# Orders of work in the first unit's heads, a buffer for v, the places of the W1 splits, and a signal for y

**Profiler page.** How to read it: one execution, slowest core, us unless ns; L and a number is a source line. 1 busy time by engine, 2 the same in 40 slices (tenths; PEclk the granted TensorE clock), 3 DMA queues, 4 the chain that set the end, 5 groups by cost and what they waited for, 6 DMA issues and landing times.

```text
span 1240.3 us, 20261 instructions
## 1 busy us (share of the span) xinstructions
PE 1179.8 (95%) x7320; PEld 1082.4 (87%) x7320; DVE 600.0 (48%) x1377; ACT 569.6 (46%) x1163; POOL 527.6 (43%) x584
## 2 busy tenths in 40 slices
PE   5778799999999998999999999999999999999998
PEld 2345588889999998999899999999999999999998
DVE  8967576766666655666666634421211212112111
ACT  6977566665556555555655545422212222122212
POOL 2036467766565656777777722111111111111111
PEclk9999999999999999999999999999999999999999
DMA  5888465344434434444554253300100000000000
GB/s 166 260 264 227 122 176 180 101 126 121 116 114 136 118 107 123 131 138 133 156 139 136 82 179 128 103 26 3 50 1 26 26 26 26 1 26 1 26 1 26
DMA packets 80067, 125.46 MB, mean 101 GB/s; under 512 B 19424, under 2 KB 42976, under 8 KB 79968
## 3 DMA queue, kind: packets, MB, share of 16 engines
q1 hardware_dynamic: 79968, 124.17, 34.0%
HBM read 104.07 MB, written 20.05 MB: 100 GB/s over the span
## 4 chain that ended last, share of the span: by engine, by line
PE 79%; DVE 10%; issue 4%; ACT 3%; POOL 2%; DMA 1%; SPq 1%; DVEq 0%; POOLq 0%; ACTq 0%
PE ps_y L1448 13%; PE ps_s L1541 12%; PE ps_y L1552 12%; PE ps_h L1429 12%; PE ps_h L1541 6%; PE ps_pt L1541 6%; PE ps_pt L1400 5%; PE ps_s L1347 4%; DVE feat L1060 4%; PE ps_pt L1366 4%; DVE prob L1093 1%; DVE wbuf L1052 1%; PE ps_pt L1429 1%; DVE wbuf L1109 1%; DVE g_b L1126 1%
## 5 line engine op out<-in xcount | busy, mean ns | idle before, releaser
L723 POOL TENSOR_TENSOR fr<-tanh_b,fr 128x384 fp32r<-128x384 f32 x72 | 73.1, 1015 | 378.0 <-ACT fr L990 378.0
L1448 PE MATMUL ps_y<-fr,wbuf 128*128 128x384 f32 x1152 | 226.3, 337 | 6.2 <-POOL fr L671 6.2
L1429 PE MATMUL ps_h<-fr,wbuf 128*128 128x384 f32 x1056 | 207.0, 340 | 0.5 <-DVE g_b L1126 0.4
L1448 PEld LDWEIGHTS ps_y<-fr,wbuf 128*128 128x128 f32 x1152 | 198.6, 188 | 7.1 <-POOL fr L671 7.1
L666 POOL TENSOR_SCALAR prob<-prob,rowinv 128x576 f32<-128x576 f32 (+1 forms) x160 | 129.8, 812 | 163.5 <-DVE rowinv L1104 148.5
L1429 PEld LDWEIGHTS ps_h<-fr,wbuf 128*128 128x128 f32 x1056 | 182.5, 189 | 1.5 <-DVE g_b L1126 0.9
L785 ACT ACTIVATE prob<-prob,negmax 128x576 f32<-128x576 f32 (+1 forms) x160 | 124.0, 775 | 120.4 <-DVE negmax L1093 119.9
L1552 PE MATMUL ps_y<-wbuf,fr 128*128 128x512 f32 x648 | 161.1, 393 | 0.0
L671 POOL TENSOR_TENSOR fr<-g_b,fr 128x384 fp32r<-128x384 f32 x96 | 97.3, 1014 | 147.1 <-ACT fr L816 147.1
L1552 PEld LDWEIGHTS ps_y<-wbuf,fr 128*128 128x128 f32 x648 | 120.5, 188 | 22.1
L1093 DVE CUSTOM_DVE_ANT_0 prob<-ps_s,biasb 128x576 f32<-128x576 f32 (+1 forms) x147 | 110.0, 748 | 7.8 <-PE ps_s L1347 4.4
(11 more groups left out here) (130 smaller groups left out, 1941.4 us busy)
## 6 DMA issues: line engine op xcount, KB each, us to landing
biasb<-bias_scratch SPq DMA_DIRECT2D x128, 216.0 KB, 2.8
raw<-k_t SPq DMA_DIRECT2D x59, 288.0 KB, 3.2
bias_scratch<-w_raw SPq DMA_DIRECT2D x72, 144.0 KB, 3.1
biasb<-bias_scratch SPq DMA_DIRECT2D x64, 144.0 KB, 2.9
w_raw<-w_chunks SPq DMA_DIRECT2D x16, 512.0 KB, 5.7
prob<-w_chunks SPq DMA_DIRECT2D x8, 768.0 KB, 4.2
raw<-v_p SPq DMA_DIRECT2D x32, 160.0 KB, 2.3
biasb<-bias_scratch SPq DMA_DIRECT2D x64, 72.0 KB, 2.7
```

Of the source, the lines that this page charges most:

```text
L1429: mm = eng.matmul(hidden_bank(u, c)[:, 0:TOK], w[:, cols], x[:, d, :], start=d == 0 and i == 0, stop=d == KC - 1 and i == 2)
L1448: mm = eng.matmul(ps_y[:, d, 0:TOK], w[:, cols], g[c % 2], start=c == 0 and i == 0, stop=c == C1 - 1 and i == 2)
```

**Old kernel.**

| what | value |
|---|---|
| time, median of 3 runs | 1240.23 us (1238.24 to 1241.77) |
| the profiled execution | 1242.15 us, span 1240.3 us |
| PE, PEld busy | 1179.8 us (95%), 1082.4 us (87%) |
| DVE, ACT, POOL busy | 600.0 (48%), 569.6 (46%), 527.6 us (43%) |
| chain that ended last | PE 79%, DVE 10%, issue 4%, ACT 3%, POOL 2% |
| granted clock of PE, mean | 0.997 |

**Computes.**

```python
bias = relu(log1p(|i - j|) / log1p(max(i, 1)) @ w1 + b1) @ w2      # per head, 576 x 576
attn = softmax(q @ k.T / sqrt(64) + bias)
x = concat_heads(attn @ v)                                         # 2304 x 512
h = x @ w_in;  x = (h - tanh(h)) @ w_out                           # layer 1, inner width 2048
g = x @ w_gate;  out = (silu(g) * (x @ w_val)) @ w_out2            # layer 2, inner width 1536
```

**Modification.** It has five parts, and the whole diff is below.

- Alone slots, VectorE: `inverse(q, 1)` is before `score(q, 2)` instead of behind it and the copy of the last transposes; `x_out` of an earlier head moves to the next slot, behind `score(q, 0)`; on ScalarE `o_part` stands behind the exp of tile 1 instead of at the end.
- v of the odd heads below 8 is loaded into a buffer of its own (`v_raw_odd`, in the space of a raw W1 tile) with its own semaphore, and each head's v is loaded one slot earlier, against `e_o` of one head less.
- Slots with W1 splits: the four tiles are split at other places of the slot on ScalarE, VectorE and GpSimd; `split_g` and `g_high` of the first chunk move in the slot of head 8.
- In all long slots, `tanh` of the second chunk is before `o_part` on ScalarE, and `gated` of the second chunk before `x_out` on VectorE.
- The last chunk of layer 1 signals the first quarter of y (`e_y_first`) when its three matmuls are through, and `y_out` of that quarter waits for it; the store of a unit's y is issued ahead of a load of v.

```diff
--- before.py
+++ after.py
@@ -113,7 +113,11 @@
     k_sum[own] += 16
     Q_SUM.append(q_sum[own])
     K_SUM.append(k_sum[own])
-V_SUM = [sum(48 if ended(hd) else 16 for hd in HEADS[:n + 1]) for n in range(NH)]
+V_SUM, v_sum = [], [0, 0]
+for hd in HEADS:
+    odd = hd.n < H and hd.n % 2 == 1
+    v_sum[odd] += 48 if ended(hd) else 16
+    V_SUM.append(v_sum[odd])
 ROUND0 = [hd.tile0 + sum(map(ended, HEADS[:hd.n])) for hd in HEADS]
 ROUNDS = TILES + sum(map(ended, HEADS))
 Y_SUM = [16 * (min(u, B) + 2 * max(0, u - B)) for u in range(PARTS + 1)]
@@ -166,6 +170,8 @@
         k_even = [wbuf[:, w1_late + i * S:w1_late + (i + 1) * S] for i in range(2)]
         q_even, q_one = (wbuf[:, w1_late + 2 * S + i * TOK:w1_late + 2 * S + (i + 1) * TOK] for i in range(2))
         raw_even = w1_raw[6][:, :, :, :, :].rearrange("p c i s n -> p (c i s n)")[:, 2 * S + 2 * TOK:]
+        v_raw_odd = w1_raw[5][:, :, :, :, :].rearrange("p c i s n -> p (c i s n)")[:, 6 * S:6 * S + JC * D]
+        v_raw_odd = v_raw_odd.rearrange("p (c d) -> p c d", c=JC)
         k_raw_even, q_raw_even = raw_even[:, 0:S], raw_even[:, S:S + TOK]
 
 
@@ -216,7 +222,7 @@
 
 
         d_row, d_const, d_w1, d_w2 = sem("d_row"), sem("d_const"), [sem(f"d_w1{i}") for i in range(C1 // 2)], [sem(f"d_w2{i}") for i in range(W2_STAGES)]
-        d_q, d_k, d_v = sem("d_q"), sem("d_k"), sem("d_v")
+        d_q, d_k, d_v, d_v_odd = sem("d_q"), sem("d_k"), sem("d_v"), sem("d_v_odd")
         d_q_even, d_k_even = sem("d_q_even"), sem("d_k_even")
         d_bias = [sem(f"d_bias{i}") for i in range(BR)]
         d_bias_out, d_y_first, d_y_rest, d_y_in, d_out = [sem(f"d_bias_out{i}") for i in range(EV)], sem("d_y_first"), sem("d_y_rest"), sem("d_y_in"), sem("d_out")
@@ -232,6 +238,7 @@
         a_xhi, v_xhi, v_xlo = sem("a_xhi"), sem("v_xhi"), sem("v_xlo")
         e_h, a_tanh, v_g, a_ghi, p_glo, e_y, a_y = (sem(x) for x in (
             "e_h", "a_tanh", "v_g", "a_ghi", "p_glo", "e_y", "a_y"))
+        e_y_first = sem("e_y_first")
         a_yhi, v_ylo, e_gv, a_sig, v_t, v_a, a_ahi, p_alo, e_out, e_last, a_out = (sem(x) for x in (
             "a_yhi", "v_ylo", "e_gv", "a_sig", "v_t", "v_a", "a_ahi", "p_alo", "e_out", "e_last", "a_out"))
 
@@ -358,6 +365,10 @@
         def own_raw(hd):
 
             return hd.n <= H and hd.n % 2 == 0
+
+        def v_odd(hd):
+
+            return plain(hd) and hd.n % 2 == 1
 
         def raw_free(hd):
 
@@ -503,16 +514,17 @@
 
             def load_v(hd):
                 if hd.n <= H:
-                    wait(eng, e_o, hd.n)
+                    wait(eng, e_o, hd.n - 1)
                 else:
                     eng.wait_ge(p_vlo, hd.n)
+                dst, signal = (v_raw_odd, d_v_odd) if v_odd(hd) else (v_raw, d_v)
                 src = v_p[hd.seq * H + hd.h, :, :].rearrange("p (c d) -> p c d", c=JC)
                 if not ended(hd):
-                    eng.dma_start(v_raw, src).then_inc(d_v, 16)
+                    eng.dma_start(dst, src).then_inc(signal, 16)
                     return
-                eng.dma_start(v_raw[:, 0:FULL, :], src[:, 0:FULL, :]).then_inc(d_v, 16)
+                eng.dma_start(dst[:, 0:FULL, :], src[:, 0:FULL, :]).then_inc(signal, 16)
                 for i in range(2):
-                    eng.dma_start(v_raw[64 * i:64 * i + 64, FULL, :], src[64:P, FULL, :]).then_inc(d_v, 16)
+                    eng.dma_start(dst[64 * i:64 * i + 64, FULL, :], src[64:P, FULL, :]).then_inc(signal, 16)
 
             def load_bias(tile):
                 if tile >= TILES:
@@ -548,21 +560,19 @@
                 load_k(HEADS[n + 2])
                 load_q(HEADS[n + 2])
                 load_bias(hd.tile0 + BR)
-                if n > 1:
-                    load_v(HEADS[n - 1])
+                load_v(hd)
                 for t in range(1, hd.nt):
                     load_bias(hd.tile0 + t + BR)
                 if n == 1:
                     for i in range(EV):
                         eng.wait_ge(d_bias_out[i], 64 * (NQUAD // 2 // EV))
-            load_v(HEADS[H - 1])
             w1_left = iter(range(W1_EARLY, C1))
             for n in range(H, NH):
                 hd = HEADS[n]
+                if hd.unit > 1 and n == FIRST_OF[hd.unit] + 1:
+                    store_y(hd.unit - 2, 0)
                 load_v(hd)
                 following = HEADS[n + 2:n + 3]
-                if hd.unit > 1 and n == FIRST_OF[hd.unit] + 1:
-                    store_y(hd.unit - 2, 0)
                 for nxt in following:
                     if not ended(hd):
                         load_q(nxt)
@@ -687,9 +697,9 @@
                     for u, c in moe:
                         split_g(u, c)
                     return
+                if v.n == H:
+                    split_g(*moe[0])
                 split_v(v)
-                for k in w1_tiles(moe)[-1:]:
-                    w1_low(k)
                 if len(moe) == 1:
                     if q is not None:
                         norm(q, 0)
@@ -700,9 +710,12 @@
                         norm(q, 1)
                     return
                 norm(q, 0)
-                split_g(*moe[0])
+                if v.n > H:
+                    split_g(*moe[0])
                 norm(q, 1)
                 split_k(p, moe)
+                for k in w1_tiles(moe)[-1:]:
+                    w1_low(k)
                 split_g(*moe[1])
                 for t in range(2, q.nt):
                     norm(q, t)
@@ -832,10 +845,12 @@
             def y_out(u, chunks=range(KC)):
                 for c in chunks:
                     if c == 0:
-                        eng.wait_ge(e_y, u * C1 + (C1 + CR))
+                        eng.wait_ge(e_y_first, u + 1)
                         eng.wait_ge(v_xlo, 2 * min(u + 2, PARTS))
                         wait(eng, d_y_first, Y_SUM[u])
                         wait(eng, d_y_rest, Y_SUM[u])
+                    if c == 1:
+                        eng.wait_ge(e_y, u * C1 + (C1 + CR))
                     eng.activation(y_stage[:, c, :], ps_y[:, c, 0:TOK], ACT.Copy).then_inc(a_y, 1)
 
             def w2_high(c):
@@ -856,8 +871,8 @@
                     if t == 0 and p is not None:
                         q_high(p, moe)
                     exp_tile(q, t)
-                if q.n >= 2:
-                    o_part(HEADS[q.n - 2], moe)
+                    if t == 1 and q.n >= 2:
+                        o_part(HEADS[q.n - 2], moe)
 
             def edge(q, v, p, moe):
                 pt_copy(v, 0)
@@ -924,9 +939,8 @@
                     tanh(*moe[0])
                 pt_high(v, 0, moe)
                 if v.n == H:
+                    g_high(*moe[0])
                     exp_tile(v, 2)
-                for k in tiles[-1:] + tiles[0:1]:
-                    w1_high(k)
                 if first:
                     y_out(u - 1, [0])
                 exp_tile(q, 0)
@@ -937,22 +951,27 @@
                     y_out(u - 1, [1, 2])
                     tanh(*moe[0])
                     pt_high(v, 2, moe)
-                g_high(*moe[0])
+                if v.n > H:
+                    g_high(*moe[0])
                 exp_tile(q, 1)
                 if first:
                     y_out(u - 1, [3])
                 else:
                     pt_high(v, 2, moe)
                 q_high(p, moe)
+                for k in tiles[-1:]:
+                    w1_high(k)
                 pt_high_end(v)
+                for k in tiles[0:2]:
+                    w1_high(k)
                 for t in range(2, q.nt):
                     exp_tile(q, t)
+                tanh(*moe[1])
                 o_part(v, moe)
-                tanh(*moe[1])
                 g_high(*moe[1])
                 if late(moe):
                     x_high(u + 1)
-                for k in tiles[1:3]:
+                for k in tiles[2:3]:
                     w1_high(k)
 
             eng.sem_inc(a_y, CR_Y)
@@ -1159,19 +1178,21 @@
                 w2_behind[:] = chunks
 
             def alone(q, v, p, moe):
-                for t in range(q.nt):
-                    score(q, t, moe)
-                    if t == 1 and p is not None:
-                        q_low(p, moe)
-                    if t == q.nt - 1 and v is not None:
-                        pt_copy_end(v)
-                    if t > 0:
-                        inverse(q, t - 1)
-                if q.n >= 2:
-                    x_out(HEADS[q.n - 2], moe)
-                inverse(q, q.nt - 1)
+                score(q, 0, moe)
+                if q.n >= 3:
+                    x_out(HEADS[q.n - 3], moe)
+                score(q, 1, moe)
+                if p is not None:
+                    q_low(p, moe)
+                inverse(q, 0)
+                inverse(q, 1)
+                score(q, 2, moe)
+                if v is not None:
+                    pt_copy_end(v)
+                inverse(q, 2)
 
             def edge(q, v, p, moe):
+                x_out(HEADS[v.n - 2], moe)
                 x_low(0, 0)
```

(15 more changed lines are left out.)

**Outcome.** Change in run time: -0.92%.

The changed kernel takes 1228.51 us (median of 4 runs, 1227.36 to 1229.83) against 1239.89 us before, a ratio of 0.9908 (95% interval 0.989 to 0.9926): 11.4 us faster.

A forecast was written before the change was run, and what follows sets the result against it. Alone, a loop of about 6.6 us a head bounds; in long slots PE does, waiting for P's low parts where W1 is split. 4 + 7 + 1 - 1.5, about 10.5 us, gives 1229.7 us, range 1223.5 to 1236.

The forecast's parts named there:

- Slots with W1 splits: Seven long slots with W1 splits: the splits' new places gain 1.0 us a slot, 7 us; 11 us at most.
- Heads alone on PE: Alone stage: the reciprocal ahead of the third maximum saves about 0.6 us for each of seven heads, 4 us.
- The loop that I priced: Alone heads: scaling, transposes, output, third scores, their maximum ahead of the second reciprocal, next scaling; about 6.6 us a head.
- VectorE and PE would then bind at 5.9 us: Alone heads, loop cut: the order of VectorE then PE, about 5.2 us busy, binds at 5.9 to 6.0 us.
- Tanh ahead where there are no W1 splits: Long slots: tanh ahead gains perhaps 1 us at unit changes, costs some 0.1 us in each of 16 PE-bound slots.
- The signal for y and the v buffer: The earlier y signal gives nothing itself, PE waiting nowhere for y copies; the v buffer ends the occasional wait for v.
- The strongest way to the other side: Evacuation delays first transposes 0.3 us in 23 long slots: 7 us lost against 4 gained, 1243 us; chance of slower 0.03.

**Why the prediction was right, and on which sum.**

The forecast was 10.5 us faster and 11.4 us came. The direction is right, and the largest term, two thirds of the sum, is right in size. That the sums agree so closely is partly luck: one term was 3 us too high and another, of 2.6 us, was not foreseen, and they made up for each other. The largest term was also put down to one cause where there are two.

**Slots with W1 splits: 7 us forecast, 7.1 measured, with the wrong owner.** This is the main cause of the result: seven slots fell from 103.40 to 96.31 us, because PE waits less for the low parts of P there: 0.8 us instead of 6.0 us in all (4.2 us of it at the second transposes of a slot). Most of the other 1.9 us lies between a tile's transposes and the scores behind them, 2.7 us before and 0.9 after over 21 places. I gave all of it to the new places of the W1 splits, and to the earlier tanh only a loss there. With tanh and gating ahead alone, on the kernel before, these slots took 97.76 us (kernel 1234.42 against 1239.83 us); with the W1 places alone 99.01 us (1233.11 against 1239.18 us). The step that failed is that I followed the tanh only to the evacuation it delays, and not to what comes behind it on ScalarE: the high parts of two W1 tiles, for which VectorE waits ahead of the low part of P, and the copy of P. In the slot before the change VectorE waited 1.11 us for those high parts and came to the low part of P 2.95 us after the transposes began; with tanh ahead it waited 0.52 us and came to it after 2.09 us, and with the new places but tanh behind after 2.36 us. Each part removes the same lateness, so their gains do not add.

**Heads alone on PE: 4 us forecast, about 1 measured and not clear of the spread.** From the first scores to the last output of the eight heads, kernels with the changed orders took 62.0 to 64.2 us and kernels with those of before 62.2 to 65.2 us; with medians of 62.5 and 63.6 us that is 1 us, less than the spread of either group. With these orders alone put back the kernel took 1228.86 us instead of 1228.51. The loop that I priced (a reciprocal standing behind the third maximum, 6.57 us a head) was real and did go. What failed is the next sentence, that VectorE and PE would then bind at 5.9 us. The same change moved each head's evacuation on VectorE into the next slot, behind the next first maximum, although the next output waits for it; that closed a loop of 6.77 us, and PE waited 7.3 us for it in seven waits. With the evacuation in its own slot the loop was gone, a head still took 5.9 to 7.0 us, the kernel took 1227.31 us, and a third limit showed: the queue that issues the DMAs was at work without a break, 12 issues in 6.38 us a head. With one load of v instead of three as well, the stage took 58.39 us and the kernel 1225.49 us. Only with both limits lifted do heads come every 6.1 us on average in the middle of the stage, near the 5.9 us that I had given the reordering by itself.

**The slot of head 8: nothing forecast, 2.6 us measured.** The profile showed PE waiting 3.2 us for the split of the first g, which stood behind a W1 split on GpSimd. I had seen neither the wait nor that the change moves both. With the first g split put back in its old place 0.7 us of it was lost (17.26 us instead of 16.60); with the W1 places put back and the g split first nothing was (16.61 us); and with the W1 places alone on the kernel before the slot took 16.70 us instead of 19.16: again two moves for one wait. Part of the 2.6 us is PE's clock, whose mean was 0.59 for 4 us behind that wait before and 1.00 after.

**Tanh ahead where there are no W1 splits: 0.5 us net loss forecast, 0.8 measured.** Each plain slot got 0.1 us longer (13.33 against 13.22 us), each of the two changes of units 0.3 us shorter. That is the mechanism that was forecast; the loss has its size, the gain is 0.6 us and not 1; with tanh behind again the 16 slots took 215.44 us instead of 216.35.

**The signal for y and the v buffer: nothing forecast for the first, nothing for either measured.** With the y parts put back the kernel took 1229.31 us (ratio 0.9916 against 0.9908, intervals overlapping). The v buffer alone gave a ratio of 1.0004.

So 1 (alone) + 2.6 (head 8) + 7.1 (W1 slots) - 0.8 (the others) makes 9.9 us, within the measured interval (9.2 to 13.6 us, from the ratio's bounds times 1239.89). The remaining 1.5 us to the median is not put down to any part.

The strongest way to the other side was that the evacuation behind tanh holds up the next transposes by 0.3 us in all long slots. In the plain slots it costs 0.1 us each; in the seven slots with W1 splits tanh ahead gains instead, 5.6 us by itself.

**What to carry to other kernels.**

Before pricing a cut loop, write down the next loop for each instruction that the same change moves: here the evacuation moved with the reciprocal and closed a loop as long as the old one. Parts of a change that take away the same wait must be priced together, and shown by taking each part away from the new kernel and adding each to the old one; doing only the first would have valued these two at 1.4 and 2.7 us, doing only the second at 4.4 and 5.6 us. And in a DMA-fed stage count the issues for each head beside the busy engines: the issuing queue has a row in no busy table.

**What the runs showed of the hardware.**

**PE's clock after an idle stretch.** PE idled 3.19 us ahead of the matmuls at 146.84 us in the kernel before. A stretch table of that kernel, columns as above:

```profile
144.00:148.00 4.00, 1.16 (x6) 1.16 (x7) 1.46 (x5) 1.02 (x3) 3.51 (x4) 0.98 0.50 142
148.00:152.00 4.00, 3.55 (x18) 3.10 (x17) 1.30 (x2) 1.61 (x3) 1.58 (x2) 0.59 0.31 91
152.00:156.00 4.00, 2.65 (x15) 2.03 (x15) 2.62 (x7) 1.85 (x4) 0.70 (x1) 1.00 0.35 85
```

From 148 to 152 us the mean granted clock was 0.59, so most of that stretch was at the lower of its two levels (1.2 and 2.4 GHz), and four transposes took 1.05 us instead of 0.60. With the W1 places alone PE idled 1.64 us there, the clock stayed at 1.00 in 144 to 148 us, and the step was 16.70 us instead of 19.16: 1.55 us less wait and 0.9 us more beside it, which is an estimate of the clock's price, as nothing else was held apart. With the v buffer alone PE idled 3.18 us in the same place, the clock was 0.75, 0.50 and 0.89 in the same three stretches, and the step took 20.57 us, 1.4 us more than before with the same orders in it. So a wait of 3.2 us cost more than 3.2 us, and not the same in every execution. The Trainium skill, "TensorE: Matmul & The Clock Gate", "Part 1: The HAM clock gate", has an idle TensorE fall back to half rate until it has been busy again; the trace agrees with the fall, at 0.59 for that stretch and at 0.50, half rate throughout, in the other kernel's.

**The issuing queue as a limit.** One issue of k or q took 0.42 to 0.43 us of SP, one of v 0.33 to 0.58 us, one of a bias tile about 0.5 us, and in the kernel with the evacuation in its own slot they stood back to back. The transfers' mean share of the 16 DMA engines was 0.82 there (95 to 128 us). The Trainium skill, "Perfetto Trace Analysis", section "What 'DMA-bound' means", names this kind of bound, a sequencer track of solid DMA slices; the trace agrees, and taking two of twelve issues away shortened the alone stretch by 3.1 us, from 61.45 to 58.39 us. The single load also moves v in fewer and longer rows, which was not tried apart from the number of issues, and the DMA engines' share rose to 0.97 with it, so they may be the limit behind this one.
